# Attention into two stages of experts: diagonal out of PSUM, spread scatters, a first tile without tables

**Trace summary.** One profiled execution on the slowest core, in us unless ns is written; L12 is line 12 of the kernel. 1 busy time (PEld: TensorE's weight loads), 2 busy tenths in 40 slices (PEclk: granted clock), 3 DMA queues, 4 the chain that ended last, 5 costly groups with the idle time before them and its releaser, 6 DMA issues.

```text
span 893.8 us, 21328 instructions
## 1 busy us (share of the span) xinstructions
PE 769.7 (86%) x5537; PEld 672.9 (75%) x5538; DVE 542.2 (61%) x1301; ACT 405.0 (45%) x788; POOL 195.7 (22%) x195
## 2 busy tenths in 40 slices
PE   0779878878717999999999999946999999999994
PEld 0667675666515988898988988835999999999994
DVE  4998898888662665647476675552563444635631
ACT  2556655657603454535354464412453443524520
POOL 3675736547210000000000000000010010010010
PEclk9999989889857999999999999977999999999998
DMA  4455547645043433515153353321551533423210
GB/s 86 120 127 118 149 115 203 173 126 142 35 165 121 163 106 105 175 36 170 36 169 106 106 171 99 107 73 46 177 189 32 176 114 112 152 71 114 95 43 24
DMA packets 49932, 103.71 MB, mean 116 GB/s; under 512 B 7609, under 2 KB 29568, under 8 KB 49888
## 3 DMA queue, kind: packets, MB, share of 16 engines
q1 hardware_dynamic: 29744, 67.73, 25.1%
q10 hardware_dynamic: 15024, 21.17, 8.6%
q0 software_dynamic: 5120, 14.26, 4.4%
HBM read 85.70 MB, written 19.01 MB: 117 GB/s over the span
## 4 chain that ended last, share of the span: by engine, by line
PE 65%; DVE 16%; issue 5%; ACT 4%; DMA 3%; SPq 3%; ACTq 2%; POOL 2%; DVEq 0%; POOLq 0%
PE bank L1216 17%; PE bank L1242 15%; PE bank L1250 9%; PE bank L1221 8%; PE bank L1231 5%; DVE Q L702 5%; DVE SF L709 2%; PE bank L1205 2%; PE bank L1183 2%; DVE Kb L712 2%; ACT wall L519 2%; DMA rk<-rk_in 1%; DVE Rq L707 1%; POOL sorted L385 1%; DVE YT L735 1%
## 5 line engine op out<-in xcount | busy, mean ns | idle before, releaser
L1216 PE MATMUL bank<-wall,xT_hi 128*128 x660 | 180.5, 410 | 1.6 <-ACT xT_hi L609 1.6
L1242 PE MATMUL bank<-wall,hT_hi 128*128 x880 | 166.8, 341 | 0.7 <-ACT hT_hi L618 0.5
L1242 PEld LDWEIGHTS bank<-wall,hT_hi 128*128 128x128 f32 x880 | 154.1, 189 | 8.2 <-issue 5.9
L795 DVE TENSOR_TENSOR wall<-raw,wall 128x1024 f32 (+1 forms) x96 | 112.0, 1221 | 62.4 <-ACT wall L519 58.1
L1216 PEld LDWEIGHTS bank<-wall,xT_hi 128*128 128x128 f32 x660 | 120.1, 193 | 22.3 <-issue 2.4
L613 ACT ACTIVATE hs<-bank 128x512 f32<-128x512 f32 x110 | 65.1, 592 | 111.1 <-PE bank L1221 111.1
L519 ACT ACTIVATE wall<-raw 128x1024 f32 (+1 forms) x96 | 95.3, 1053 | 41.0 <-issue 41.0
L427 POOL DMA_INDIRECT sorted<-yrow,slot x28 | 27.2, 972 | 314.7 <-DVE yrow L937 314.7
L1221 PE MATMUL bank<-wall,xT_lo 128*128 x330 | 94.4, 395 | 0.0
L618 ACT ACTIVATE hT_hi<-bank 128x512 fp32r<-128x512 f32 x110 | 59.8, 596 | 76.0 <-PE bank L1231 76.0
L1250 PE MATMUL bank<-wall,hT_lo 128*128 x440 | 90.7, 348 | 0.0
(11 more groups left out here) (194 smaller groups left out, 1118.5 us busy)
## 6 DMA issues: line engine op xcount, KB each, us to landing
raw<-wall_in SPq DMA_DIRECT2D x96, 512.0 KB, 4.4
xin<-sorted ACTq DMA_DIRECT2D x59, 194.0 KB, 3.0
rk<-rk_in SPq DMA_DIRECT2D x48, 192.0 KB, 3.8
wb<-w_in SPq DMA_DIRECT2D x48, 96.0 KB, 3.4
v_in<-v_src ACTq DMA_DIRECT2D x24, 192.0 KB, 3.4
vT<-vT_in ACTq DMA_DIRECT2D x48, 96.0 KB, 4.1
sorted<-padrow SPq DMA_DIRECT2D x16, 194.0 KB, 2.3
sorted<-yrow,slot POOLq DMA_INDIRECT x28, 2.6
```

Of the source, the lines that this page charges most:

```text
L795: v.tensor_tensor(w_lo[:, slot, cols], raw[:, q], w_hi[:, slot, cols].bitcast(F32), ALU.subtract).then_inc(w_split, 1)
L1216: pe.matmul(bank[n][:, :], xT_hi[:, k, :], w[:, bass.ds(slot, 1), cols].rearrange("p o n -> p (o n)"), start=(k == 0 and w is w_hi), stop= ...
L1242: pe.matmul(bank[2][:, 0:DM], hT_hi[:, j, :], w[:, bass.ds(slot, 1), W2 + j * DM:W2 + (j + 1) * DM].rearrange("p o n -> p (o n)"), start=( ...
```

**Timings so far.**

| | us |
|---|---|
| median of three runs | 890.63 |
| the profiled execution | 895.52 |
| its span | 893.8 |
| PE busy | 769.7 (86%) |
| VectorE (DVE) busy | 542.2 (61%) |
| ScalarE (ACT) busy | 405.0 (45%) |
| GpSimd (POOL) busy | 195.7 (22%) |

**Task.**

```python
for t in range(S):                                   # attention, per batch and head
    cur = einsum('bhd,bhe->bhde', u * k[t], v[t])    # the diagonal term
    y[t] = einsum('bhd,bhde->bhe', r[t], state + cur)
    state = w[t][..., None] * state + einsum('bhd,bhe->bhde', k[t], v[t])
...
logits = xn @ en.T / tau                             # rows of x and of expert_emb by their norms
expert_idx = argmax(logits, axis=1)
gate_w = 1 / sum(exp(logits - max(logits)))
out[mask] = gate_w[mask] * (relu(x[mask] @ w1[e]) @ w2[e])     # for each expert e
...
# second stage: logits = x @ w_gate, the same top expert, times a sigmoid gate of its own
```

**Patch.** The diagonal sums are no longer copied from PSUM by ScalarE and multiplied by GpSimd: VectorE multiplies them by v straight from PSUM (`spread`), one unit ahead. The four transfers of a chunk are issued one per unit, in the last unit of the next chunk and the three after it; those of the last two chunks stay together. The token numbers are written by GpSimd. The router's logits of the attention go to four column tiles of 32 columns, one per batch, and are turned back with one transpose. Keys and rows share a PSUM bank, and the keys are transposed earlier. At the start of either expert stage the first tile is loaded from row 0 as soon as the first padding block is written, without the tables; the rest of the padding is waited for ahead of ScalarE's copy. The padding's row numbers are written before VectorE's splits. Left out below are declarations, the small setup of the wider constants, one step less in the norms, and the rare path for inputs out of range.

```diff
-                    sp.dma_start((sorted1, sorted2)[m][bass.ds(row, P), :], padrow[:, :]).then_inc(pads_done[m], 16)
+                    sp.dma_start((sorted1, sorted2)[m][bass.ds(row, P), :], padrow[:, :]).then_inc(pads_done[m] if e else pad0_done[m], 16)
...
-            def scatter(n, q):
+            def tokens(n, c, q):
                 gp.wait_ge(rts[0]["slots"], n + 1)
                 gp.wait_ge(row_copied, min(B * n + B, UNITS))
+                gp.iota(rows[:, q, :, TOK], [[S, B]], base=c * C, channel_multiplier=1, allow_small_or_imprecise_dtypes=True).then_inc(toks, 1)
+                gp.wait_ge(toks, n + 1)
+
+            def scatter(q, blocks):
                 part(gp)
-                for b in range(B):
+                for b in blocks:
                     gp.indirect_dma_start(
                         out=sorted1, out_offset=bass.IndirectOffsetOnAxis(ap=slot4[:, q, b:b + 1].bitcast(U32), axis=0),
                         in_=rows[:, q, b, :], in_offset=None, bounds_check=SLOTS - 1, oob_is_err=False)\
-                      .then_inc(rts[0]["sorted"], 16)
+                      .then_inc(landed[q][b], 16)
...
-                par = b % 2
-                gp.wait_ge(v_loaded[b], 48 * (c + 1))
-                gp.wait_ge(d_copied, u + 1)
-                if u >= 2:
-                    gp.wait_ge(yt_ready, u - 1)
-                gp.tensor_tensor(dv[:, par], vT[:, b], dsum[:, par], ALU.mult).then_inc(dv_ready, 1)
                 if nu is not None:
                     masks(nu, nb)
                 if u + 2 < UNITS:
                     products(u + 2, (b + 2) % B)
                 if b == B - 1 and c > 0:
-                    scatter(c - 1, (c - 1) % 2)
+                    tokens(c - 1, c - 1, (c - 1) % 2)
+                    scatter((c - 1) % 2, range(B) if c == NCHUNK - 1 else range(1))
+                elif c > 1:
+                    scatter(c % 2, range(b + 1, b + 2))
...
-            def copy_d(u, b):
-
-                act.wait_ge(d_done, u + 1)
-                if u >= 2:
-                    act.wait_ge(dv_ready, u - 1)
-                act.activation(dsum[:, b % 2], bank[2][:, :].rearrange("p (a t) -> p a t", a=PAIRS), ACT.Copy).then_inc(d_copied, 1)
...
-                if b == 0 and c > 1:
-                    act.wait_ge(rts[0]["sorted"], 16 * B * (c - 1))
-                x = bank[7][:, :].rearrange("p (h e) -> p h e", e=HALF)[:, :, 0:D]
+                if c > 1:
+                    act.wait_ge(landed[c % 2][b], 16 * (c // 2))
+                x = bank[4][:, :].rearrange("p (h e) -> p h e", e=HALF)[:, :, 0:D]
...
-                act.activation(lT[:, :], bank[3][0:E, :], ACT.Copy, scale=en[:, 8:9]).then_inc(rts[0]["lt"], 1)
+                act.activation(lT[:, :], bank[3][:, 0:C], ACT.Copy, scale=en[:, 8:9]).then_inc(rts[0]["lt"], 1)
...
-                    copy_d(nu, nb)
+                    copy_kt(nu, nb)
...
-                    act.wait_ge(rts[0]["sorted"], 16 * B * NCHUNK)
+                    for q in range(2):
+                        for b in range(B):
+                            act.wait_ge(landed[q][b], 16 * NCHUNK // 2)
                 else:
                     act.wait_ge(moes[0]["sc"], 16 * last + 32)
-                act.wait_ge(pads_done[m], 16 * E)
+                act.wait_ge(pad0_done[m], 16)
+                act.dma_start(xin[:, :], (sorted1, sorted2)[m][0:P, :]).then_inc(mo["x_in"], 16)
+                act.sem_inc(mo["ext"], 1)
                 act.wait_ge(tabs[m], 1)
-                act.sem_inc(mo["ext"], 1)
-                load_rows(0)
                 last = act.value_load(tab[0:1, m, TAB_LAST:TAB_LAST + 1], min_val=E - 1, max_val=TILES - 2)
+                act.wait_ge(pads_done[m], 16 * E - 16)
...
+            def spread(u, c, b):
+                v.wait_ge(v_loaded[b], 48 * (c + 1))
+                v.wait_ge(d_done, u + 1)
+                v.tensor_tensor(dv[:, b % 2], bank[2][:, :].rearrange("p (a t) -> p a t", a=PAIRS), vT[:, b], ALU.mult).then_inc(dv_ready, 1)
+
             def step(c, u, b, nu, nb):
                 par = b % 2
+                if u == 0:
+                    spread(0, 0, 0)
                 if c > 0 and b == 2:
                     norms1(c - 1, c - 1)
                     choose1(c - 1)
                 if nu is not None:
                     pre(nu, nb)
+                if u + 1 < UNITS:
+                    spread(u + 1, (u + 1) // B, (b + 1) % B)
...
-                if n > 1:
-                    v.wait_ge(rt["sorted"], 16 * B * (n - 1))
-                v.tensor_scalar(rows[:, q, :, TOK], tokbase[:, :], float(c * C), None, ALU.add)
...
+                if n % NCHUNK == NCHUNK - 1:
+                    v.tensor_copy(padi[:, 0, :], sum8[:, :]).then_inc(padaddr[0], 1)
...
-                v.tensor_copy(padi[:, 0, :], sum8[:, :]).then_inc(padaddr[0], 1)
...
+            v.wait_ge(fl_ready, 1)
+            bad = v.value_load(flag[0:1, 0:1], min_val=0, max_val=1)
             place1(LC, LC, LC % 2)
             for q in (1, 2):
                 split_lo(0, 0, q)
             counts1(link)
             tables(0, link)
-            bad = v.value_load(flag[0:1, 0:1], min_val=0, max_val=1)
...
-                    pe.wait_ge(d_copied, u)
+                    pe.wait_ge(dv_ready, u)
...
+                if u > 2:
+                    pe.wait_ge(sq_done, u - 2)
+                elif u > 0:
+                    pe.wait_ge(kt_copied, u)
...
+                pe.wait_ge(kt_copied, min(u + 3, UNITS))
+                if u >= UNITS - 2:
                     pe.wait_ge(sq_done, u)
                 for a in range(PAIRS):
-                    last = pe.transpose(bank[7][:, a * C:(a + 1) * C], YT[:, c % 2, b, a, :], ident[:, :])
+                    last = pe.transpose(bank[4][:, a * C:(a + 1) * C], YT[:, c % 2, b, a, :], ident[:, :])
...
-                    last = pe.matmul(bank[3][0:E, :], rtW1[:, a, :], YT[:, half, :, a, :], start=(a == 0), stop=(a == PAIRS - 1))
+                    for b in range(B):
+                        last = pe.matmul(bank[3][EW * b:EW * b + EW, 0:C], rtW1[:, a, :], YT[:, half, b, a, :],
+                                         start=(a == 0), stop=(a == PAIRS - 1), skip_group_check=True)
...
-                    last = pe.transpose(bank[3][:, b * E:(b + 1) * E], lT[:, b * C:(b + 1) * C], ident[0:E, 0:E])
+                last = pe.transpose(bank[3][:, C:2 * C], lT[:, :], ident[:, :])
...
                     diagonal(nu, nb)
+                    keys(nu)
...
+                transpose_x(0)
+                for n in range(2):
+                    first_product(0, n, 0, E * RAWS * m)
                 pe.wait_ge(tabs[m], 1)
-                slot, pieces = weights(0)
-                transpose_x(0)
-                first_product(0, 0, slot, pieces)
-                first_product(0, 1, slot, pieces)
```

More of the change, by code:

```diff
@@ L29 @@
 LIVE = 3
+EW = 32
 SEG = PAIRS * C1
@@ L83, in build @@
         before = sb("before", [P, P])
-        tokbase = sb("tokbase", [P, B])
         iota8 = sb("iota8", [P, E])
@@ L91, in build @@
         zero = sb("zero", [P, 1])
+        tiny = sb("tiny", [P, 1])
         padrow = sb("padrow", [P, ROW])
@@ L101, in build @@
         flag = sb("flag", [1, 1], I32)
-        en = sb("en", [E, 9])
-        rtW1 = sb("rtW1", [P, PAIRS, E])
+        en = sb("en", [P, 9])
+        rtW1 = sb("rtW1", [P, PAIRS, EW])
         rtW2 = sb("rtW2", [P, KC, 2 * E])
@@ L131, in build @@
             u_in = sb1("u_in", [P, PAIRS])
-            emb = sb1("emb", [E, DM])
-            embs = sb1("embs", [E, DM])
+            emb = sb1("emb", [P, DM])
+            embs = sb1("embs", [P, DM])
             rk = sb1("rk", [P, 2, 2, PAIRS, C])
@@ L148, in build @@
             rkp = sb1("rkp", [P, 2, PAIRS, C])
-            dsum = sb1("dsum", [P, 2, PAIRS, C])
             dv = sb1("dv", [P, 2, PAIRS, C])
@@ L152, in build @@
             YT = sb1("YT", [P, 2, B, PAIRS, C])
-            lT = sb1("lT", [E, B * C])
+            lT = sb1("lT", [P, C])
             wchk = sb1("wchk", [P, PAIRS, C])
@@ L191, in build @@
         pads_done = [sem(f"pads_done{m}") for m in range(2)]
+        pad0_done = [sem(f"pad0_done{m}") for m in range(2)]
         q_ready, iq_ready, sf_ready, r_ready, k_ready = (sem(n) for n in ("q_ready", "iq_ready", "sf_ready", "r_ready", "k_ready"))
@@ L195, in build @@
         kt_done, kt_copied, su_done = sem("kt_done"), sem("kt_copied"), sem("su_done")
-        rk_mult, d_done, d_copied, dv_ready = sem("rk_mult"), sem("d_done"), sem("d_copied"), sem("dv_ready")
+        rk_mult, d_done, dv_ready, toks = sem("rk_mult"), sem("d_done"), sem("dv_ready"), sem("toks")
         y_done, s_ready, s_added = sem("y_done"), sem("s_ready"), sem("s_added")
@@ L206, in sems @@
             return {n: sem(prefix + n) for n in names.split()}
-        rts = [sems("rt0_", "lt_ps lt lg lgc root shifted ex oh cnt rread step slots sorted"),
+        landed = [[sem(f"landed{q}_{b}") for b in range(B)] for q in range(2)]
```

(96 more changed lines are left out.)

1 line of the change is left out of this document (removed).

**Effect.** The kernel now needs 2.7% less time.

The kernel after takes 866.57 us (863.27 to 868.02) where the one before takes 890.11 us beside it: a ratio of 0.9729, 95% interval 0.9699 to 0.9759, or 24 us less. It lies inside the range of 840 to 871 us, and 12 us above the forecast of 855.

The account below looks back on a forecast made before the run. The prediction took attention as bound mostly by VectorE. Attention minus 21 us, first hand-over minus 11 and second minus 4 summed to minus 36, giving 855 us, range 840 to 871.

Parts of the forecast that it names:

- way to the other side: Attention: VectorE's 17 us of new work land on the path, slow scans stay, about 893 us; chance of slower 0.04.
- slow scans: Attention: VectorE's scans held right behind the four scatters by GpSimd's backlog return to normal length, saving 23 us.
- shared stretches: Attention: fewer stretches shared by GpSimd and VectorE should give back some 8 us more.
- additions that wait for GpSimd's product: Attention: VectorE's waits for GpSimd's diagonal product vanish, about 10 us (five scatters, some 2 us each).
- the new product on VectorE: Attention: VectorE multiplies the diagonal out of PSUM itself, 24 times about 0.7 us, costing 17 us.
- loads of r and k: Attention: these loads become the limit in a few units and take back 3 us of the gain.
- first hand-over: From attention to the first expert stage's first tile: minus 11 of a possible 13 us.
- shorter logits: Behind attention: logits take 3.54 us on the path, and column tiles should halve them.
- The early padding numbers and the first tile: First hand-over: numbers about 2.7 us earlier; tile waits for one pad, no table; its 6.30 us load escapes weight loads.
- The second hand-over: Second expert stage's start: copy still waits for the last pad; only the load behind it and its issue go, minus 4 us.

**Why the prediction was right, and where its steps missed.**

**The main cause.** The time fell by 24 us mainly because VectorE, which bounds the attention, is no longer held behind GpSimd. Before, GpSimd multiplied the diagonal sums by v, and behind the scatters of a chunk it ran its arithmetic without a gap; one VectorE operation with both inputs in SBUF was held until the run ended. Four scans took 7.51, 7.53, 4.70 and 7.16 us where 1.22 is their time. With the diagonal on VectorE and the scatters spread, none of these scans is over 1.45 us, and the chunk of four units between two such places takes 33.1 us where it took 38.0 (scans starting at 103.16 and 141.13 us before, 103.51 and 136.64 after). With the diagonal back on GpSimd and the scatters back together the kernel took 884.91 us, a ratio to the kernel before of 0.994, against 0.973 and 0.971 for the kernel after in two measurements (0.972 in the mean), and its attention took 213.7 us against 194.9. So these two steps carry some 20 of 24 us.

**Which of the two.** The prediction took them as one: less work on GpSimd and at most one scatter in a unit. They are not equal. With only the diagonal back on GpSimd the ratio is 0.990; with only the scatters back together it is 0.980. Spread scatters with the diagonal on GpSimd still left four scans of 5.0 us, because product, masks and the next product stood behind a single scatter without a gap. Moving the diagonal is the larger part, 13 us with scatters together (0.9942 to 0.9798) and 16 with scatters spread (0.9901 to 0.972); spreading the scatters adds 7 once the diagonal has moved, and 4, within the intervals, without that. The prediction's way to the other side, that slow scans stay because single scatters stall VectorE and the time is 893 us, came half true with the diagonal back on GpSimd: the scans stayed long, but behind GpSimd's arithmetic and not behind the scatter, and the kernel took 880.55 us.

**The shared stretches, the step that missed most.** The attention as a whole came out near the forecast: from its first scan to its last addition it took 217.7 us before and 194.9 after, 23 us less in the traces, where minus 21 was forecast. But one term of that sum had the wrong sign, and others made up for it, which is luck.

| term, us | forecast | traces |
|---|---|---|
| slow scans | -23 | -23.0 |
| additions that wait for GpSimd's product (four) | -10 | -9.8 |
| the new product on VectorE (0.68 us, 24 times) | +17 | +16.3 |
| less sharing with GpSimd | -8 | about +8 |
| loads of r and k | +3 | -2.9 |
| not in the forecast: waits for PE -3.9 and ScalarE -1.4, token numbers moved to GpSimd -3.4 | 0 | -8.7 |
| what is left over (records overlap) | 0 | about -2 |

Fewer shared stretches were to give back 8 us. They did in four early units with no scatter and no choice of experts among them (scans starting at 39.64 and 70.30 us before, 39.97 and 70.34 after): these took 30.7 and 30.4 us in spite of 2.7 us of new products. Over all 24 units they did not. The other operations with two inputs in SBUF (second scan, the products Rq and Kb, the state's product) took 87.5 us before and 96.6 after, 96.2 in a second trace of that kernel, and the operations that choose expert and slot took, without the token numbers, 27.6 and 26.2. The product Kb shows it (ns: min, median, max; before, then after):

```profile
L712 DVE TENSOR_TENSOR Kb<-rk,SF x24: 691/693/1583, 25.1 to 225.9; 128x512 f32<-128x512 f32 x24
```

```profile
L714 DVE TENSOR_TENSOR Kb<-rk,SF x24: 691/1578/1593, 27.1 to 206.7; 128x512 f32<-128x512 f32 x24
```

Before, behind a long hold GpSimd had done its work, and VectorE ran a stretch undisturbed. After, the two take turns in most units. So a few long holds were traded for many short ones, and the gain is the difference.

**Loads of r and k.** The 3 us that they were to take did not come: VectorE waited 1.3 us for them after, and 4.2 before.

**The first hand-over.** From the last addition to ScalarE's copy of the first tile minus 11 us was forecast, shorter logits and earlier padding numbers among them; the traces give 34.4 and 26.0 us, minus 8.4. The logits were to take half their 3.5 us on the path, and that step failed. By PE's records their products shrank from 3.60 to 1.08 us, but the scaling copy that waits for them started 3.64 us behind the first of them before and 4.42 after (ScalarE and PE rows of the timeline, before, then after):

```profile
240.95 3.60 PE L1070 MATMUL bank<-YT,rtW 128*8 128x512 f32 x8
...
244.59 0.68 ACT L509 ACTIVATE lT<-bank,en 8x512 f32<-8x512 f32 x1 [1.05 <-PE bank L1070]
```

```profile
220.40 1.08 PE L1088 MATMUL bank<-YT,rtW 128*32 128x128 f32 x32
...
224.82 0.37 ACT L509 ACTIVATE lT<-bank,en 128x128 f32<-128x128 f32 x1 [1.72 <-remote]
```

In the six other traces of kernels with column tiles it is 4.3 to 4.7 us. In all seven ScalarE sits idle for 1.6 to 2.1 us ahead of the copy, and the traces name no engine that it waits for. The code has one wait there, for the last of these products. The ends of PE's records are modelled, so they may stand too early; whether the products really became shorter is open. From the last addition to the slots the path grew from 11.1 to 12.0 us.

The early padding numbers and the first tile did pay: 23.3 us from slots to copy before, 19.8 and 20.3 in the two kernels with the old start and early numbers, 14.0 after. The load itself took 3.56 us where it took 6.30 before, and 6.05 and 6.91 with the old start. What it waits for now is not the padding but the last scatters: in the chain of the kernel after their landing is the last link ahead of it.

```profile
235.85 4.12 DMA sorted<-rows,slot
```

Behind the first products some of it is given back: PE's transposes, which came 0.2 us behind the products before, stood 1.9 us in "issue". From the copy of the first tile to the first result of the stage it takes 22.8 us, and 25.0 in the second trace, where it took 21.2.

**The second hand-over.** Forecast minus 4 us; from the first padding row issued to the copy of the first tile it took 14.9 us before and 9.7 after. With the first tile loaded by the tables again, in both stages, the kernel took 874.28 us, a ratio of 0.984 against 0.972.

**What was not in the sum.** The wider constants need three more small loads, and attention starts 1.9 us later (first scan at 23.86 instead of 21.94 us; 23.75 to 23.98 in the six other traces with them). With scatters, diagonal and first tile all taken back, the rest of the change ran at 1.0024 of the kernel before: it costs about 2 us where the forecast had counted some 4 us of gain in logits and padding numbers.

**The 12 us by which the forecast was too low.** The traces differ by 32 us, 4 short of the forecast's 36: the attention gave 2 more, the first hand-over nearly 3 less, the late start cost 2, and the second stage's start gave some 3 of 4 once the slower beginning of the first stage is counted in. The other 8 us are the difference between these two traces and the medians. The forecast priced its steps in an execution of 895.52 us, 5 us above the median of its kernel, and took them off that median; in which steps those 8 us lie is not known.

**The lock.** The rows read like an exclusive turn, in which one engine waits while the other's instruction runs. In the kernel after, a VectorE product with both inputs in SBUF takes 1.59 us beside GpSimd's and one takes 0.69 without it, while the two operations with one input in PSUM keep their time whatever GpSimd does (ns: min, median, max in the view of one tile, kernel after):

```profile
L719 DVE TENSOR_TENSOR dv<-bank,vT x24: 676/678/690, 32.0 to 213.3; 128x512 f32<-128x512 f32 x24
...
L746 DVE TENSOR_TENSOR YT<-bank,dv x24: 690/692/692, 39.4 to 218.8; 128x512 f32<-128x512 f32 x24
```

The Trainium skill, "SBUF — State Buffer", section "Who interferes with whom", says that a VectorE instruction with two SBUF inputs contends with a GpSimd instruction that reads SBUF, and that one with at most one SBUF input, outside the two-port modes, does not. Both halves agree with these rows. So the product out of PSUM is cheap on VectorE not only by being short: in none of its 24 places did it wait for GpSimd.

**What to carry to other kernels.**

When an operation of the bounding engine is long a few times and normal otherwise, compare its end with the end of the neighbour's unbroken run of work, and count what can queue up in that run, not only the event in front of it. Count also what the undisturbed stretches behind a long hold were worth, since they go with it. A product that reads PSUM may be best on VectorE even when VectorE is the bound, if it takes one off GpSimd. The start of a stage, taken ahead of its tables, pays what it removes from the path less what then waits behind it: count to the first result of the stage, and look at what the wider constants add at the kernel's beginning.

**What the runs showed of the hardware.**

- A VectorE operation that is held behind GpSimd can wait for a whole run of its instructions, not only for one. Its end stands behind the run's end by the same rest each time: 1.09 us for the scan (7.51, 7.53, 4.70 and 7.16 us long in the kernel before, 5.02 with only the diagonal back on GpSimd), 0.23 and 0.22 us for a 128x192 product of 0.36 us (6.64 us long with diagonal and scatters both back, 1.67 with the scatters alone). GpSimd's instructions lose nothing meanwhile: a product takes 1.25 to 1.30 us, two masks together 1.21 to 1.25. In other units the two take turns, one instruction each.
- In the long holds shown the run began right behind a scatter, but that alone does not make one: in the kernel after, GpSimd's masks at 97.12 us start 0.03 us behind a scatter's end, and the turns pass. What decides it is open.
- A scatter's issue on GpSimd does not hold VectorE: in the kernel after a scan took its 1.22 us beside one of 1.16 us.

```profile
95.93 1.16 POOL L393 DMA_INDIRECT sorted<-rows,slot  x1 [1.03 <-ACT AT L484]
96.07 1.22 DVE L704 TENSOR_TENSOR_SCAN Q<-wb,reset 128x516 f32<-128x516 f32 x1
```
